# Reordering the v, f, q and k loads of a gated-attention kernel, and moving the w_ch2 load to GpSimd's queue

**Profile.** The page is one execution under the profiler, slowest core; times in us unless marked ns, Lnnn a source line. Parts: engine busy times, 40 slices in busy tenths (PEclk is TensorE's granted clock), DMA queues, the critical chain, the costliest instruction groups (busy, mean ns, idle before and its releaser), DMA issues.

```text
span 753.6 us, 13451 instructions
## 1 busy us (share of the span) xinstructions
PE 696.0 (92%) x5418; PEld 665.7 (88%) x5418; DVE 432.2 (57%) x854; ACT 287.0 (38%) x464; POOL 123.0 (16%) x120
## 2 busy tenths in 40 slices
PE   4886977988999999999999999989999999999998
PEld 3663966877999999999989999979999999999998
DVE  5976574882657885666862413564455455456324
ACT  5772353450453551454531302363232332233211
POOL 1008600000000000000000000026442442443330
PEclk9996898998999999999999999998999999999999
DMA  9897345444502544405100360031004004003101
GB/s 136 147 218 237 46 48 87 76 48 64 84 16 42 85 65 58 71 4 89 26 2 22 132 246 10 12 117 41 22 21 137 21 11 155 24 12 96 32 1 63
DMA packets 182735, 53.20 MB, mean 71 GB/s; under 512 B 163760, under 2 KB 180656, under 8 KB 182672
## 3 DMA queue, kind: packets, MB, share of 16 engines
q1 hardware_dynamic: 179216, 47.62, 31.2%
q10 hardware_dynamic: 3456, 4.72, 1.7%
HBM read 42.86 MB, written 9.44 MB: 69 GB/s over the span
## 4 chain that ended last, share of the span: by engine, by line
PE 61%; SPq 16%; DVE 13%; ACT 5%; issue 3%; DMA 1%; ACTq 0%; DVEq 0%
PE bank L1119 17%; PE bank L1121 17%; PE bank L1120 17%; SPq L448 13%; PE bank L1303 2%; PE bank L1163 2%; DVE decay L858 2%; DVE hl L952 1%; SPq L488 1%; DVE kd L868 1%; PE bank L1193 1%; ACT L671 1%; PE bank L1187 1%; DVE qd L879 1%; DVE qd L884 1%
## 5 line engine op out<-in xcount | busy, mean ns | idle before, releaser
L638 POOL TENSOR_TENSOR zf<-xa,sincos 128x384 f32<-128x384 f32 x48 | 49.2, 1045 | 522.7 <-PE bank L1121 411.0
L1119 PE MATMUL bank<-uth,w1h 128*128 128x384 f32 x288 | 99.1, 344 | 4.0 <-DVE hl L952 2.8
L1119 PE MATMUL bank<-zh,wth 128*128 128x384 f32 x288 | 100.5, 349 | 0.0
L1119 PE MATMUL bank<-w2h,hh 128*128 128x384 f32 x288 | 99.4, 345 | 0.0
L1120 PE MATMUL bank<-zl,wth 128*128 128x384 f32 x288 | 97.5, 338 | 0.0
L1121 PE MATMUL bank<-zh,wtl 128*128 128x384 f32 x288 | 97.5, 338 | 0.0
L1120 PE MATMUL bank<-utl,w1h 128*128 128x384 f32 x288 | 96.9, 337 | 0.0
L1121 PE MATMUL bank<-uth,w1l 128*128 128x384 f32 x288 | 96.9, 337 | 0.0
L1121 PE MATMUL bank<-w2h,hl 128*128 128x384 f32 x288 | 96.5, 335 | 0.0
L1120 PE MATMUL bank<-w2l,hh 128*128 128x384 f32 x288 | 96.4, 335 | 0.0
L712 ACT ACTIVATE hh<-bank 128x384 fp32r<-128x384 f32 x96 | 46.7, 488 | 114.2 <-PE bank L1121 114.2
(11 more groups left out here) (140 smaller groups left out, 1280.5 us busy)
## 6 DMA issues: line engine op xcount, KB each, us to landing
v_in<-in_v_dram SPq DMA_DIRECT2D x24, 192.0 KB, 3.7
w_raw<-in_moe_w_ch_dram SPq DMA_DIRECT2D x6, 768.0 KB, 15.5
x_spill<-u_tile ACTq DMA_DIRECT2D x24, 192.0 KB, 2.2
xa<-x_spill SPq DMA_DIRECT2D x24, 192.0 KB, 3.7
xr<-x_spill SPq DMA_DIRECT2D x24, 192.0 KB, 3.3
out_dram<-out_t SPq DMA_DIRECT2D x24, 192.0 KB, 2.1
gate_raw<-in_f_logit_dram SPq DMA_DIRECT2D x3, 1152.0 KB, 9.5
f_blk<-in_f_logit_dram SPq DMA_DIRECT2D x72, 32.0 KB, 2.2
```

The source lines that it names most:

```text
L638: ins = pool.tensor_tensor(zf[:, k % 2, i, :], xa[:, k % C, :], sincos[k % 2][:, i, :], ALU.mult)
L1119: pe.matmul(out_ap, wh, xh, start=start, stop=False)
```

**Timings so far.**

- median of 3 runs: 756.02 us
- profiled execution, its time: 755.32 us
- its span: 753.6 us
- mean granted TensorE clock: 0.973
- TensorE (PE) busy: 696.0 us (92%)
- VectorE (DVE) busy: 432.2 us (57%)
- ScalarE (ACT) busy: 287.0 us (38%)
- GpSimd (POOL) busy: 123.0 us (16%)
- small loads of f blocks: 144, median 2.1 us from issue to landing
- v loads: 24, median 3.7 us from issue to landing

**Reference program.**

```python
f = 1.0 / (1.0 + np.exp(-f_logit))                       # attention, per head
for t in range(S):
    state = f[:, :, t, :, None] * state + np.einsum('bhd,bhe->bhde', k[:, :, t], v[:, :, t])
    y[:, :, t] = np.einsum('bhd,bhde->bhe', q[:, :, t], state)
x = y.transpose(0, 2, 1, 3).reshape(B, S, H * D)         # (4, 768, 384)

h = x.transpose(0, 2, 1) @ U @ V                         # first block, rank 32
u = x + h.transpose(0, 2, 1)
x = u + np.maximum(u @ w_ch1, 0.0) @ w_ch2               # w_ch1 384 x 1536

theta = x @ w_theta                                      # second block
y = w_tok_r @ (x * np.cos(theta)) + w_tok_i @ (x * np.sin(theta))
u = x + y
out = u + np.maximum(u @ w_ch, 0.0)
```

**Patch.** The diff does four things. Chunk pairs are no longer loaded one ahead of v: f of a pair, then v of its first chunk, then q and k, then v of its second chunk; the first pair of batch 1, with both v chunks, is issued ahead of the flag's wait. The three w_ch2 loads are issued by GpSimd, after a wait for the last gate load. In the first pass of the loop steps f and G of chunk 0 move ahead into the first MLP steps, and the weights of `ROOM` change for the opening steps (these take effect in the first pass only, as later passes leave out the eight opening steps from the spread). The copies of a chunk's end decay into `ends` are made for batch 0 only.

```diff
@@ -98,7 +98,7 @@
 
 
 
-ROOM = {"f": 3, "G": 5, "L": 3, "K": 4, "N": 4, "T": 4, "qk": 6, "A": 5, "y": 0, ("y", C - 1): 6, ("A", 0): 16, ("T", 5): 7}
+ROOM = {"f": 3, "G": 5, "L": 3, "K": 4, "N": 4, "T": 4, "qk": 6, "A": 5, "y": 0, ("y", C - 1): 6, ("A", 0): 16, ("T", 5): 7, ("f", 1): 5, ("G", 1): 8, ("L", 0): 5, ("K", 0): 8, ("N", 0): 8, ("T", 0): 8}
 
 
 def w_bank(step):
@@ -129,7 +129,15 @@
         return [(0, s) for s in UP0 + DN[0] + UP1 + under]
     first = UP0.index(TAIL[-1])
     out = [(0, s) for s in UP0[:first]]
-    for s in spread(UP0[first:] + DN[0] + UP1, ATTENTION[BEGIN * (b > 0):], PE_NS, ROOM):
+    begun = BEGIN
+    if b == 0:
+        begun = 2
+        out = []
+        for s in UP0[:first]:
+            out.append((0, s))
+            if s in (("up", 0, 1), ("up", 0, 3)):
+                out.append((1, ATTENTION[s[2] // 2]))
+    for s in spread(UP0[first:] + DN[0] + UP1, ATTENTION[begun:], PE_NS, ROOM):
         out.append((1 if s in ATTENTION else 0, s))
     for n, s in enumerate(DN[1]):
         out.append((0, s))
@@ -448,13 +456,16 @@
                         sp.dma_start(dst[32 * i:32 * i + 32, p, 8 * half:8 * half + 8, 0:wide],
                                      rows.rearrange("(j r) d -> r j d", r=32)).then_inc(loaded[half], 16)
 
-            def load_pair(a, c):
+            def load_f_pair(a, c):
                 n = pair(a, c)
                 if n < 2:
                     sp.wait_ge(pe_r, r_done(0, "f", C - 1))
                 else:
                     sp.wait_ge(dve_ft, 2 * (n - 1))
                 load_blocks(a, c, f_logit, f_blk, s_fb)
+
+            def load_qk_pair(a, c):
+                n = pair(a, c)
                 if n < 2:
                     sp.wait_ge(pe_r, r_done(0, "k", C - 1))
                 else:
@@ -483,12 +494,10 @@
             load_gate(3)
             for n in range(3):
                 sp.dma_start(w1_raw[:, n, :], w_ch1[n * P:(n + 1) * P, :]).then_inc(s_w1[n], 16)
-            for n in range(3):
-                ks = slice(n * KF // 3, (n + 1) * KF // 3)
-                sp.dma_start(w2_raw[:, ks, :], w_ch2.rearrange("(k p) n -> p k n", p=P)[:, ks, :]
-                             ).then_inc(s_w2[n], 16)
-            ahead = [(a, c) for a in range(1, B) for c in range(0, C, 2)]
-            load_pair(*ahead[0])
+            load_f_pair(1, 0)
+            load_qk_pair(1, 0)
+            load_v(1, 0)
+            load_v(1, 1)
             sp.wait_ge(dve_flag, 1)
             g_flag = sp.value_load(general[0:1, 0:1], min_val=0, max_val=1)
             with sp.If(g_flag > 0):
@@ -506,10 +515,10 @@
                                  g_out[:, :, :, :].rearrange("p c h d -> p c (h d)")).then_inc(g_stored, 16)
                     sp.wait_ge(g_stored, 16 * g + 16)
                     sp.sem_inc(g_out_free, 1)
-            for n, (a, c) in enumerate(ahead):
-                if n + 1 < len(ahead):
-                    load_pair(*ahead[n + 1])
+            for a, c in [(a, c) for a in range(1, B) for c in range(0, C, 2)][1:]:
+                load_f_pair(a, c)
                 load_v(a, c)
+                load_qk_pair(a, c)
                 load_v(a, c + 1)
 
 
@@ -590,6 +599,11 @@
                                    base=base, pattern=[[-sign * 64, 2]], channel_multiplier=sign
                                    ).then_inc(s_const, 1)
 
+            pool.wait_ge(s_gate[2], 16)
+            for n in range(3):
+                ks = slice(n * KF // 3, (n + 1) * KF // 3)
+                pool.dma_start(w2_raw[:, ks, :], w_ch2.rearrange("(k p) n -> p k n", p=P)[:, ks, :]
+                               ).then_inc(s_w2[n], 16)
             for n in range(3):
                 pool.wait_ge(s_w1[n], 16)
                 pool.tensor_copy(w1h[:, n, :], w1_raw[:, n, :]).then_inc(pool_w1h, 1)
@@ -860,7 +874,7 @@
                 elif kind == "N":
                     n = C * a + c
                     dve.wait_ge(act_p, n + 1)
-                    if isinstance(a, int):
+                    if a == 0:
                         dve.tensor_copy(ends[:, c, :], decay[:, c % 2, :, P - 1]).then_inc(dve_ends, 1)
 
                     if n >= 2:
```

**Predicted.** The prediction aimed at the first pass of the loop, where TensorE waits for v behind SyncE's queue and loses clock. Sum: 756.0 - 11 - 5 + 2.5 = 742.5, say 742 us, range 736 to 750.

**After the run.** Faster: a run takes 1.6% less time than it did.

The changed kernel takes 742.78 us (median of 4 runs, 740.49 to 743.57); the kernel before took 754.71 us beside it. The ratio is 0.984, 95% interval 0.982 to 0.986, so 1.6% faster. The profiled span went from 753.6 to 738.7 us and the mean granted clock of TensorE from 0.973 to 0.982. The profiled execution of the kernel after is the fastest of its four (740.49 us; the other three have clocks of 0.977 to 0.979), so the span is 14.9 us shorter where the median time is 11.9 us shorter.

What follows compares the result with a forecast made beforehand.

Steps and rivals of the forecast that it cites:

- v stops being last: First pass of the loop: with v between f and q, 11 of TensorE's 13 us of v waits are saved.
- the third point: Chunk 4's v waits for chunk 1's state, holding back q and k: 2 to 3 us lost over three batches.
- 5 us from the clock loss and an earlier start: First pass: 5 us gained from TensorE's lowered clock (about 6 us) and SyncE freed from a 9.30 us w_ch2 issue.
- 2 to 3 us lost over three batches: Pair's 32 q and k loads, about 17 us, issue after v's wait and arrive close to chunk 4's transposing.
- The copies left out on VectorE are off the path: Chunk-end copies on VectorE: claimed tiny and off TensorE's path, with no time counted for them.
- The way to the other side: w_ch2 delays w_ch1 and the first MLP step, q and k stall VectorE: near 761 us; chance of slower 0.04.
- The rival that the new spread of the first pass does the work: First pass: if the spread were a main part, the new order alone would take about 749 to 751 us; no chance given.

**Why the prediction was right.**

The main cause is the order of SyncE's issues. In the kernel before, the v chunks of batch 1 stood behind the 48 small loads of the next chunk pair, some 26 us of issuing, and TensorE waited 13.0 us for v_in in the first pass of the loop. With the order of loads changed and nothing else, the kernel took 741.0 us against 755.7; with everything changed but the order it took 753.1. The full change took 742.8, where 742 was forecast. That the two agree within 1 us is in part luck: the forecast took 13.5 us off 756.0 (and rounded down), and the change gave 11.9 us off the 754.7 measured beside it.

- *v stops being last; 11 of the 13 us of waits come back.* The mechanism is right: all waits for v_in were gone, 13.0 us. The first v is issued at 90.0 instead of 116.5 us, and chunk 4's at 127.6 instead of 169.6. But not all of it came back as time: over the whole profiled execution TensorE was idle for 48.4 us instead of 57.6, 9.2 us less, since other waits grew, that for VectorE's kd most. The forecast, 11 less the 2.5 of the third point, was 8.5.
- *5 us from the clock loss and an earlier start.* The clock is right: the granted clock rose from 0.91 and 0.93 to 1.00 in the windows of 110 to 150 and 150 to 200 us, and 0.09 x 33.18 + 0.07 x 43.35 is 6 us. Over the whole execution the same 5418 matmuls kept TensorE busy for 690.3 us instead of 696.0, 5.7 less. The clock had fallen at the idle pieces of 5.26 and 6.12 us, which are gone; with the old order put back, pieces of 4.2, 3.0 and 4.4 us were there again and the two windows had 0.87 and 0.97. The earlier start is the step that failed: the prediction took SyncE to be freed from a 9.30 us issue of w_ch2. That issue was long while the DMA engines were full (shares 1.06 and 0.93 from 50 to 70 us). With w_ch2 on GpSimd's queue, the next 16 small loads were held up instead, for 24.3 us where they take 14.3 with w_ch2 on SyncE; the loads of the first pair ended 0.8 us earlier than in the kernel before (89.97 for 90.80), and the first MLP matmul moved from 76.8 to 76.4 us. With w_ch2 put back on SyncE the changed kernel took 741.1 us, no slower.
- *2 to 3 us lost over three batches, as q and k of a pair stand behind a v that waits for an earlier chunk's state.* Wrong in its mechanism: in the trace after, nothing waited for the q and k blocks. SyncE did wait for a free v buffer, 49.8 us in all (before 11.2), but in the old order it had stood 47.5 us before block loads until VectorE freed their buffers; the slack has only changed its place. A loss of about that size did occur, in another wait: TensorE's waits for VectorE's kd grew from 7.6 to 10.4 us over the run (9.1 with the order of loads alone, 7.8 with the old spread put back), and VectorE was not waiting for a load when it made kd.
- *The copies left out on VectorE are off the path.* Consistent: there were 18 of them of 0.16 us each, about 3 us of VectorE time, and the run that kept them beside the new order was no slower. They were not put back alone.
- *The way to the other side: w_ch2 on GpSimd's queue delays w_ch1.* There is a trace of it: GpSimd's last w1h cast began at 63.4 us and took 3.9, instead of 62.5 and 1.5. But the first MLP matmul was not later.

The rival that the new spread of the first pass does the work is out: with the old spread put back the changed kernel took 741.5 us. The new spread only shifts work ahead: TensorE is busy for 27.7 us from 80 to 110 us, where it is 24.5 with the old spread put back, and then waits 6.6 us for kd up to 205 us instead of 4.0.

**What to carry to other kernels.**

On a queue that issues in order and is busy without a gap, a load's lateness is what stands ahead of it: sort the issues by when each is needed, with the cheap ones (here one issue of 0.45 us) ahead of the long series (48 of about 0.5 us). Ask of a long issue whether it waits for the issuing or for the DMA engines: here it waited for the DMA engines, and moving it to another engine's queue gave nothing. And count what a wait does to TensorE's clock beside the wait itself, here about 6 us on 13.

**What the runs showed of the hardware that was not expected.**

A DMA issue's length moved to the next issue: with the three w_ch2 issues (11.45 us together) off SyncE's queue, the next 16 small loads took 24.31 instead of 14.29 us, so that the queue came free only 1.0 us earlier. Both kernels moved the same bytes in that time (245 and 246 GB/s from 47 to 74 us), and the issues were short again, 0.45 us each, from about 70 us, where the DMA share had fallen to about 0.4.

The same wait cost clock in one execution and none in another. Both kernels here have the new order and the new spread; the first row is of the one with w_ch2 put back on SyncE, the second of the changed kernel:

```profile
140.00:150.00 10.00, 8.81 (x53) 8.59 (x54) 6.78 (x15) 4.29 (x7) 0.00 (x0) 0.83 0.50 69
140.00:150.00 10.00, 9.05 (x62) 8.61 (x63) 8.31 (x20) 4.78 (x8) 0.00 (x0) 1.00 0.49 66
```

In the first, TensorE had waited 2.76 us for kd ahead of 141.19 us, in the second 2.73 us ahead of 140.79. The first execution took 743.01 us, the second 740.49.
